# Attention and two MLPs: the split weights of each MLP's first chunk go to DRAM and are loaded by its later chunks

## The diff under test

The first chunk of each MLP sums and splits its weights as before, and each finished slot is also written to a DRAM tensor. The two later chunks load finished slots from there instead of loading, summing and splitting again. In the first chunks the low part of w_out is made by VectorE instead of GpSimd; so are the last two low parts of x at each chunk's end. GpSimd's sums of x wait for the end of the pair's first matrix.

```diff
--- before.py
+++ after.py
@@ tensors in DRAM that keep the split weights @@
+    wh_kept = nc.dram_tensor("wh_kept", (2 * NP1 + NP2, P, 28 * P), FP32, kind="Internal").ap()
+    wo_kept = nc.dram_tensor("wo_kept", (NP1 + NP2, P, 4 * DM), FP32, kind="Internal").ap()
@@ what is split, what is fetched @@
+        def splits(r):
+            return chunk_of(r) == 0
...
+        def hidden_id(m):
+            return m % (2 * NP1) if m < 2 * PAIRS1 else 2 * NP1 + pair_of(pair_with(m))
...
         for r in range(FPAIRS):
-            if r + 1 < FPAIRS:
+            if r + 1 < FPAIRS and splits(r + 1):
                 units += [("hidden", m) for m in matrices(r + 1)]
-            units.append(("out", r))
+            if splits(r):
+                units.append(("out", r))
@@ SyncE @@
+            def keep_unit(u):
+                what, i = units[u]
+                if what == "hidden":
+                    at_least(sp, w_split, hidden_id(i) + 1)
+                    sp.dma_start(wh_kept[hidden_id(i)], Wh[slot_of(i)][:, :, :, :, :].rearrange("p a w k f -> p (a w k f)").bitcast(FP32))\
+                        .then_inc(slot_kept[slot_of(i)], 16)
+                else:
+                    at_least(sp, wo_split, out_id(i) + 1)
+                    sp.dma_start(wo_kept[out_id(i)], Wo[i % 2][:, :, :, :].rearrange("p a f d -> p (a f d)").bitcast(FP32))\
+                        .then_inc(wo_kept_done[i % 2], 16)
+
+            def fetch_hidden(m):
+                before = before_in_slot[m]
+                sp.wait_ge(prod_done, 7 * (before + 1))
+                if splits(pair_with(before)):
+                    at_least(sp, slot_kept[slot_of(m)], 16 * kept_by(before))
...
+                sp.dma_start(Wh[slot_of(m)][:, :, :, :, :].rearrange("p a w k f -> p (a w k f)").bitcast(FP32), wh_kept[hidden_id(m)])\
+                    .then_inc(slot_in[slot_of(m)], 16)
+
+            def fetch_out(r):
+                sp.wait_ge(out_done, out_at(r - 2, 0, out_tiles(r - 2) - 1))
...
+                sp.dma_start(Wo[r % 2][:, :, :, :].rearrange("p a f d -> p (a f d)").bitcast(FP32), wo_kept[out_id(r)])\
+                    .then_inc(wo_in[r % 2], 16)
...
+                if 7 <= n < 11:
+
+                    some = slice((n - 7) * 7 * P, (n - 6) * 7 * P)
+                    at_least(sp, w_split, 1)
+                    sp.dma_start(wh_kept[0][:, some], Wh[0][:, :, :, :, :].rearrange("p a w k f -> p (a w k f)").bitcast(FP32)[:, some])\
+                        .then_inc(slot_kept[0], 16)
...
+            for u in range(5, SPLIT1):
                 load_unit(u)
-                what, r = units[u]
-                if what == "out" and r > PAIRS1 + 1 and pair_of(r) == 1:
+                if u > 5:
+                    keep_unit(u - 4)
+                if u == 5:
+                    keep_unit(1)
...
+            for r in range(NP1, PAIRS1):
+                if r + 1 < PAIRS1:
+                    fetch_hidden(2 * r + 2)
+                    fetch_hidden(2 * r + 3)
...
+                fetch_out(r)
+            for u in range(SPLIT1 + 3, len(units)):
+                load_unit(u)
+                keep_unit(u - 3)
...
+            for r in range(PAIRS1 + NP2, FPAIRS):
+                if r + 1 < FPAIRS:
+                    fetch_hidden(PAIRS1 + r + 1)
...
+                fetch_out(r)
@@ GpSimd @@
-            def out_lo(r):
...
-            def next_x_lo(r):
...
@@ GpSimd, next_x @@
+                gp.wait_ge(prod_done, 7 * matrices(r)[0] + 7)
                 x_total((T1, T3, T2, T4)[pair_of(r) - 1], k)
@@ GpSimd, the loop over pairs @@
-                    next_x(r)
-                    out_lo(r)
-                    next_x_lo(r)
+                if 0 < r < FPAIRS - 1 and splits(r + 1):
+                    for m in matrices(r + 1):
                         sums(unit_at["hidden", m])
+                next_x(r)
@@ TensorE, product (out1 and out2 the same with wo_split and wo_in) @@
-                at_least(pe, w_split, m + 1)
+                if splits(pair_with(m)):
+                    at_least(pe, w_split, hidden_id(m) + 1)
+                else:
+                    at_least(pe, slot_in[slot_of(m)], 16 * fetched_by(m))
@@ ScalarE, hi_unit @@
+                    act.wait_ge(prod_done, 7 * (before + 1))
+                    if splits(pair_with(before)):
+                        act.wait_ge(slot_kept[slot_of(i)], 16 * kept_by(before))
@@ ScalarE, nonlinear @@
+                at_least(act, x_split, 7 * (x_of[m] + 1))
@@ ScalarE, pair1 and pair2: the calls of hi_unit @@
-                hi_unit(unit_at["hidden", new[0]])
+                if splits(r + 1):
+                    hi_unit(unit_at["hidden", new[0]])
...
-                hi_unit(unit_at["out", r])
+                if splits(r):
+                    hi_unit(unit_at["out", r])
@@ VectorE @@
+            def out_lo(r):
+                if r < 0 or not splits(r):
+                    return
+                slot, u = Wo[r % 2], unit_at["out", r]
+                dve.wait_ge(w_hi_done, u + 1)
+                dve.tensor_tensor(slot[:, 1, :, :], raw_of(u), slot[:, 0, :, :].bitcast(FP32), ALU.subtract)\
+                    .then_inc(wo_split, 1)
@@ VectorE, pair1 @@
-                if r > 0 and first_in_chunk(r):
-
-                    for i in range(3):
-                        lo_part(value, i)
                 take_c21(gate)
+                if r > 1:
+                    out_lo(r - 1)
                 take_c12(gate)
...
-                for i in range(3):
-                    lo_part(new[0], i)
+                if splits(r + 1):
+                    for i in range(3):
+                        lo_part(new[0], i)
...
+                if ends:
+                    x_to_lo(X_ORDER[5], k)
+                    x_to_lo(X_ORDER[6], k)
```

More of the change, by code:

```diff
@@ L309, in build_program, with pair_with, out_id, kept_by @@
             last_in_slot[slot_of(m)] = m
+        def splits(r):
+            return chunk_of(r) == 0
+        def pair_with(m):
+            return m // 2 if m < 2 * PAIRS1 else m - PAIRS1
+        def hidden_id(m):
+            return m % (2 * NP1) if m < 2 * PAIRS1 else 2 * NP1 + pair_of(pair_with(m))
+        def out_id(r):
+            return pair_of(r) + (0 if r < PAIRS1 else NP1)
+        def kept_by(m):
+            return sum(slot_of(i) == slot_of(m) and splits(pair_with(i)) for i in range(m + 1)) + 3 * (slot_of(m) == 0)
+        def fetched_by(m):
+            return sum(slot_of(i) == slot_of(m) and not splits(pair_with(i)) for i in range(m + 1))
+        def out_kept_by(r):
+            return sum(i % 2 == r % 2 and splits(i) for i in range(r + 1))
+        def out_fetched_by(r):
+            return sum(i % 2 == r % 2 and not splits(i) for i in range(r + 1))
         units = [("hidden", m) for m in matrices(0)]
         for r in range(FPAIRS):
-            if r + 1 < FPAIRS:
+            if r + 1 < FPAIRS and splits(r + 1):
                 units += [("hidden", m) for m in matrices(r + 1)]
-            units.append(("out", r))
+            if splits(r):
+                units.append(("out", r))
         w1_out = w_out
@@ L427, in build_program @@
         wo_split = sem("wo_split")
+        slot_kept = [sem(f"slot_kept{i}") for i in range(3)]
+        slot_in = [sem(f"slot_in{i}") for i in range(3)]
+        wo_kept_done = [sem(f"wo_kept_done{i}") for i in range(2)]
+        wo_in = [sem(f"wo_in{i}") for i in range(2)]
         x_summed = sem("x_summed")
@@ L504, in load_unit @@
                     if what == "hidden":
-                        at_least(sp, w_split, i + 1)
+                        at_least(sp, w_split, hidden_id(i) + 1)
                     else:
-                        at_least(sp, wo_split, i + 1)
+                        at_least(sp, wo_split, out_id(i) + 1)
                 sp.dma_start(raw_of(u), source(units[u])).then_inc(raw_in[u % NRAW], 16)
+            def keep_unit(u):
+                what, i = units[u]
+                if what == "hidden":
+                    at_least(sp, w_split, hidden_id(i) + 1)
+                    sp.dma_start(wh_kept[hidden_id(i)], Wh[slot_of(i)][:, :, :, :, :].rearrange("p a w k f -> p (a w k f)").bitcast(FP32))\
+                        .then_inc(slot_kept[slot_of(i)], 16)
+                else:
+                    at_least(sp, wo_split, out_id(i) + 1)
+                    sp.dma_start(wo_kept[out_id(i)], Wo[i % 2][:, :, :, :].rearrange("p a f d -> p (a f d)").bitcast(FP32))\
[5 more added lines that the diff above has]
+                    at_least(sp, slot_kept[slot_of(m)], 16 * kept_by(before))
+                source = m - 2 * NP1 * (pair_with(m) // NP1) if m < 2 * PAIRS1 else m - NP2 * chunk_of(pair_with(m))
+                at_least(sp, slot_kept[slot_of(source)], 16 * kept_by(source))
+                sp.dma_start(Wh[slot_of(m)][:, :, :, :, :].rearrange("p a w k f -> p (a w k f)").bitcast(FP32), wh_kept[hidden_id(m)])\
+                    .then_inc(slot_in[slot_of(m)], 16)
+            def fetch_out(r):
```

(78 more changed lines are left out.)

## The program it belongs to

```python
def reference(q, k, v, w_gate, w_val, w_out, w2_in, w2_out):
    # q, k, v: (4, 8, 576, 64); block-causal mask with blocks of 64
    scores = np.matmul(q, k.transpose(0, 1, 3, 2)) / 8.0
    scores = np.where(mask, scores, -1e9)
    attn = np.exp(scores - scores.max(-1, keepdims=True))
    attn = attn / (attn.sum(-1, keepdims=True) + 1e-9)
    x = np.matmul(attn, v).transpose(0, 2, 1, 3).reshape(2304, 512)
    g = x @ w_gate                                  # (2304, 1536)
    x = (g / (1 + np.exp(-g)) * (x @ w_val)) @ w_out   # (2304, 512)
    h = x @ w2_in                                   # (2304, 2048)
    return np.where(h > 0, h, np.exp(np.minimum(h, 0)) - 1) @ w2_out
```

## Baseline

| | |
|---|---|
| median of 3 runs | 1052.6 us (1052.3 to 1054.13) |
| the profiled execution: time, span | 1053.88 us, 1052.1 us |
| TensorE matmul busy | 1009.1 us (96%) |
| TensorE weight load busy | 927.1 us (88%) |
| VectorE busy | 845.3 us (80%) |
| ScalarE busy | 569.6 us (54%) |
| GpSimd busy | 573.4 us (54%) |
| granted TensorE clock, share of full | 0.992 |
| DMA | 82.88 MB, mean 79 GB/s |

### Profiler output for the unedited kernel

The page is one execution under the profiler, slowest core; times in us unless marked ns, Lnnn a source line. Parts: engine busy times, 40 slices in busy tenths (PEclk is TensorE's granted clock), DMA queues, the critical chain, the costliest instruction groups (busy, mean ns, idle before and its releaser), DMA issues. The chain is left out here.

```text
span 1052.1 us, 15652 instructions
## 1 busy us (share of the span) xinstructions
PE 1009.1 (96%) x5742; PEld 927.1 (88%) x5742; DVE 845.3 (80%) x1161; ACT 569.6 (54%) x1115; POOL 573.4 (54%) x468
## 2 busy tenths in 40 slices
PE   8999999979999999999999999999999999999998
PEld 7999999868888888888888888998879888788887
DVE  6888888877777977778977778888889888897783
ACT  6999999843334554435343444544364444644542
POOL 3677687685444555454755553665545745445330
PEclk9999999989999999999999999999999999999999
DMA  5454545331111121111111221122113122141211
GB/s 142 114 124 121 130 127 125 86 103 60 60 61 63 64 75 61 61 60 60 60 61 63 81 77 42 48 73 80 55 66 127 55 81 71 50 139 42 81 40 60
DMA packets 109484, 82.88 MB, mean 79 GB/s; under 512 B 61536, under 2 KB 92256, under 8 KB 109408
## 3 DMA queue, kind: packets, MB, share of 16 engines
q1 hardware_dynamic: 108352, 81.62, 26.1%
q10 hardware_dynamic: 1056, 0.26, 0.1%
HBM read 72.35 MB, written 4.79 MB: 73 GB/s over the span
## 5 line engine op out<-in xcount | busy, mean ns | idle before, releaser
L954 PE MATMUL ps_h<-xs_hi,Wh 128*128 128x384 f32 x1680 | 437.7, 341 | 31.1 <-DVE kept L1406 18.8
L954 PEld LDWEIGHTS ps_h<-xs_hi,Wh 128*128 128x128 f32 x1680 | 303.5, 189 | 65.6 <-DVE kept L1406 19.6
L636 POOL TENSOR_TENSOR Wo<-raw,Wo 128x1024 fp32r<-128x1024 f32 x42 | 103.6, 2468 | 334.3 <-ACT Wo L1159 334.3
L994 PE MATMUL ps_y<-Wo,u_hi 128*128 128x512 f32 x576 | 180.9, 395 | 0.0
L954 PE MATMUL ps_h<-xs_lo_t,Wh 128*128 128x384 f32 x480 | 162.7, 339 | 0.0
L978 PE MATMUL ps_y<-u_hi,Wo 128*128 128x512 f32 (+1 forms) x576 | 143.8, 336 | 2.5 <-DVE u_lo L1618 2.5
L1441 DVE TENSOR_TENSOR Wh<-raw,Wh 128x512 fp32r<-128x512 f32 x118 | 141.2, 1236 | 1.0 <-ACT Wh L1167 1.0
L1212 ACT ACTIVATE X<-X 128x768 f32<-128x768 f32 x84 | 70.9, 844 | 110.6 <-DVE X L1421 86.3
L954 PE MATMUL ps_h<-xs_lo_b,Wh 128*128 128x384 f32 x360 | 121.2, 337 | 0.0
L1186 ACT ACTIVATE kept<-ps_h 128x384 f32<-128x384 f32 x60 | 29.0, 484 | 166.4 <-PE ps_h L954 166.4
L1224 ACT ACTIVATE u_hi<-X 128x768 fp32r<-128x768 f32 x84 | 71.1, 847 | 86.3 <-DVE X L1612 44.7
(11 more groups left out here) (102 smaller groups left out, 2058.6 us busy)
## 6 DMA issues: line engine op xcount, KB each, us to landing
raw<-in_moe_w_out SPq DMA_DIRECT2D x42, 512.0 KB, 4.3
raw<-in_moe_w_in SPq DMA_DIRECT2D x24, 512.0 KB, 4.8
raw<-in_moe_w_gate SPq DMA_DIRECT2D x18, 512.0 KB, 3.6
raw<-in_moe_w_val SPq DMA_DIRECT2D x18, 512.0 KB, 3.7
o_sum<-o_both SPq DMA_DIRECT2D x32, 144.0 KB, 2.5
rcp_cols<-rcp_rows SPq DMA_DIRECT2D x32, 144.0 KB, 3.3
k_nat<-in_k SPq DMA_DIRECT2D x32, 128.0 KB, 2.6
v_nat<-in_v SPq DMA_DIRECT2D x32, 128.0 KB, 2.8
```

The source lines that it names most:

```text
L636: gp.tensor_tensor(slot[:, 1, :, :], raw_of(u), slot[:, 0, :, :].bitcast(FP32), ALU.subtract)\
L954: last = pe.matmul(bank(m, b), slot[:, part, w, kt, :], moving, start=first and kt == 0 and j == 0, stop=kt == 1 and j == 2, skip_group_ch ...
L994: last = pe.matmul(ps_y[:, t * BANK:(t + 1) * BANK], u[r % 2][:, f, toks], slot[:, part, f, :], start=first_in_chunk(r) and f == 1 and j == 0,
```

## Expected

The prediction took TensorE to bound the kernel behind about 205 us. Its terms summed as 1052.6 - 14 - 2 + 3 + 1 = 1040.6, say 1040 us, range 1030 to 1054.

## Timing with the edit

Change in run time: -3.5%.

The kernel after takes 1015.06 us (median of 4 runs, 1014.49 to 1017.11) against 1052.45 us before (4 runs): 37.4 us less, a ratio of 0.9647 with a 95% interval of 0.9628 to 0.9667. The profiled execution has a span of 1013.3 us, against 1052.1 us before.

The account below looks back on a forecast made before the run.

Parts of the forecast that it names:

- TensorE bounds the kernel, and what ends most of its gaps is VectorE's first sum, which comes late: Whole kernel: TensorE sets the time; VectorE's late first sum of a product causes 18.8 us of waits from 195 us on.
- taking 82.5 us of low parts from it recovers 14 of the 21 us lost in the later chunks of the first MLP: First MLP, 360 to 672 us: dropping VectorE's low parts of hidden weights (49.8 + 32.7 us) recovers 14 of 21 us.
- The fall to about 52% busy: First MLP's later chunks, 360 to 672 us: VectorE falls from 78% to about 52% busy.
- a quiet GpSimd: First MLP's later chunks: VectorE's operations gain further from it, beyond the fall to about 52% busy; no size given.
- VectorE's added 1.3 us a pair in the first chunks costs 3 us: First chunks: VectorE takes over w_out's low parts, about 1.3 us for each of 14; perhaps 3 us reach TensorE.
- 2 us in the later chunks of the second MLP: Second MLP, 800 to 1052 us: TensorE is idle for 5.9 us, tail included; 2 us counted as gain.
- Nothing for the transfers: Transfers of weights: 4.7 MB in a 25 us pair, 190 GB/s, DMA share about 0.57; no cost counted.
- 1 us for stores beside attention: Beside attention: the added stores cost 1 us.
- The strongest way to the other side: Stores and fetches share an issuing queue; late transfers hold slots: 0.4 us in 42 pairs, half the gain gone, 1061 us; slower 0.18.

## Review

### Why the prediction was right or wrong

The prediction gave 1040 us, in a range of 1030 to 1054, with 0.75 for faster. The direction was right; the kernel took 1015.1 us, a gain of 37.4 us and not of 12, outside the range.

**The main cause of the outcome.** In the kernel before, GpSimd's low part of w_out, one subtraction of 1,024 elements and 2.40 us, ran at the end of each pair just where VectorE made low parts of the hidden weights. VectorE stood still meanwhile: its two low parts took 3.19 us and not the 1.56 us that they took beside shorter instructions of GpSimd. It then came late with the first sum that TensorE needs in the next pair, and each steady pair of the first MLP took 24.75 us in place of 23.12 us. The change ends that meeting twice over: by giving the subtraction to VectorE, and by dropping it in the later chunks. With nothing changed but this one instruction cut into four pieces the kernel took 1019.6 us, and with it moved to VectorE alone 1020.2 us, so 31 to 32 of the 37 us. The transfers added to the moves bring the rest, from 1021.0 to 1015.1 us, 2.8 us of it in the second MLP by the cut at its first and last matrix. They gain 24.5 us by themselves (1027.0 us), with the first chunk's steady pairs still at 24.75 us and the later ones at 23.12 us; that this is the same cause fits, but the transfers take away VectorE's low parts and GpSimd's at once, and no run parts them.

The pairs have a floor, which tells how much there was to gain. With that first sum 3.87 us behind ScalarE's copy of the pair's first product a steady pair took 24.75 us, with 2.34 us 23.22 us, and with anything from 1.04 to 2.24 us 23.12 us. So each pair could gain 1.63 us and no more, and in the later chunks, where VectorE had its low parts taken away as well and the sum came only 1.04 us behind, that bought nothing further.

The Trainium skill, page "SBUF — State Buffer", section "Who interferes with whom", says that a VectorE instruction with two inputs in SBUF contends with a GpSimd instruction that reads SBUF, and that the engine which starts first has the shared pair of ports for its whole instruction while the other blocks. By that rule a low part which VectorE begins during GpSimd's subtraction ends its own length after it; the trace agrees, with an end at 776.19 us, 1.08 us behind GpSimd's at 775.11 us, for a subtraction that takes 1.22 us alone. The four pieces fit it as well: VectorE's two low parts took 1.56 us beside them in place of 3.19 us. And VectorE's operation at 772.75 us, which has one of its inputs in PSUM, took its usual 0.55 us inside the same subtraction of GpSimd.

**TensorE bounds the kernel, and what ends most of its gaps is VectorE's first sum, which comes late.** Right for the first MLP. These waits fell from 18.8 to 2.0 us, and TensorE is now busy for the whole of the first MLP's second chunk. In the second MLP the kernel before shows none of them.

**VectorE works in order and comes late; taking 82.5 us of low parts from it recovers 14 of the 21 us lost in the later chunks of the first MLP.** Here the prediction failed, in the reason and so in the size. The fall to about 52% busy came as forecast (72.06 of 138.9 us), but the gain did not hang on it. With every chunk still splitting its weights, and VectorE given w_out's low parts besides, steady pairs took 23.12 us in every chunk. The stretch from the second chunk's start to the end of the first MLP lost 21.2 us (302.5 to 281.3 us), about all that I had counted as lost there. I had read the 49.8 us of the low parts from raw tiles as work. Their mean per element should have warned: in that stretch the ones of 1,024 elements, from the sums, took 1,309 ns, while those from raw tiles took 1,035 ns for 512 or 256 elements. At 1.02 us for two of them, as where GpSimd stood idle, the 25 matrices come to 25.5 us, so by this estimate about half of the 49.8 us was waiting. The prediction did say that VectorE's operations would gain from a quiet GpSimd, but it put no term to it, and this was the term that mattered.

**VectorE's added 1.3 us a pair in the first chunks costs 3 us.** Wrong in sign: the first MLP's first chunk became 8.1 us shorter, and that of the second 3.3 us. I priced GpSimd's departure at nothing and VectorE's addition at its own length. The addition fell into time that VectorE spent waiting for TensorE, and the departure freed the one spot that mattered. By the first MLP alone this term is off by 11 us.

**2 us in the later chunks of the second MLP.** Mis-sized: they lost 6.1 us, though up to the last matrix TensorE was marked idle for only 3.2 us there. So I was wrong to take idle time as the bound of the gain: TensorE's busy time fell as well, from 236.5 to 233.5 us. The whole second MLP lost 9.4 us, around the starts and ends of its chunks; its steady pairs take 15.69 us in both kernels. At one such end VectorE met the same subtraction (2.97 us for a low part of 1.22 us). 6.4 us of the 9.4 come with that subtraction moved to VectorE alone and 6.0 us with it cut in four, so most of this gain has the same cause.

**Nothing for the transfers, 1 us for stores beside attention.** Right for the transfers: at a DMA share of 0.53 to 0.71 TensorE waited for none, and a matrix landed in 7.3 us. The 1 us did not show; the first result of the MLP was copied at 202.43 us before and 202.30 us after. The strongest way to the other side, transfers that hold the slots, did not come.

What stays open: whether the 1.56 us of the two low parts beside short instructions of GpSimd, where they take 1.02 us beside an idle GpSimd, is the same holding for shorter times; and which effect of the transfers, fewer instructions on VectorE or on GpSimd, gives their last 6 us. Neither was isolated.

### What to carry to other kernels

Where an engine comes late, ask first why its instructions take as long as they do. Compare one instruction's time at the critical spot with the same instruction elsewhere in the trace, and look at what GpSimd does at that moment. Then ask whether that spot is on the path: beside the same subtraction VectorE's low parts took 3.50 us in a pair of the second MLP, and the steady pairs there did not get shorter without it. An instruction off the critical path can set the pace through what it holds while it runs: cutting it up, or moving it to a spot where the other engine waits anyway, can be worth as much as removing the work. And an alternative place has its own price: with GpSimd's subtraction put one pair later each steady pair of the first MLP gained 1.63 us, and most of it was lost again in a few long waits of TensorE where chunks begin (1048.6 us in all, against 1051.4 us).

### What the runs showed of the hardware

- A subtraction of 1,024 elements by GpSimd (2.40 us) held VectorE's subtractions up until about its end: one that takes 1.22 us took 2.97 us and was done 1.08 us behind GpSimd's. Four of 256 elements took 4.58 us beside the same work of VectorE and delayed it far less (1.56 us against 3.19 us). GpSimd paid for this: a piece of 256 elements took 0.73 us at the least and up to 1.81 us.
- Five subtractions of 208 elements, 4.37 us of GpSimd beside VectorE, did not move the kernel's time (1020.9 us against 1021.0 us): what a neighbour costs is not told by its busy time.
- Behind a wait of 5.93 us TensorE's granted clock was 0.50 from 365 to 371 us, where the kernel before, without that wait, had 1.00 in the same pair.
- DMA at 265 GB/s and a share of 0.71 in the first chunk (66 GB/s and 0.21 before) did not slow the pairs: that chunk's steady pairs took 23.12 us, as they did without the transfers.
